# Top-k attention masks as a subtracted ramp: ScalarE makes it, GpSimd subtracts it, turned copies are relus

**Trace summary.** How to read it: one execution, slowest core, us unless ns; L and a number is a source line. 1 busy time by engine, 2 the same in 40 slices (tenths; PEclk the granted TensorE clock), 3 DMA queues, 4 the chain that set the end, 5 groups by cost and what they waited for, 6 DMA issues and landing times.

```text
span 1214.1 us, 19552 instructions
## 1 busy us (share of the span) xinstructions
PE 1182.4 (97%) x6644; PEld 1061.5 (87%) x6644; DVE 893.9 (74%) x1551; ACT 696.0 (57%) x1252; POOL 658.1 (54%) x402
## 2 busy tenths in 40 slices
PE   5888999999999999999999999999999999999998
PEld 5777989899999998999889999999999988998877
DVE  7999997988988951456756665656565648887876
ACT  7777766677777654442343333333333337887776
POOL 4867876565666668753497666666666630000000
PEclk8899999999999999999999999999999999999999
DMA  8034334243342332332232232222222122222230
GB/s 183 26 93 153 106 104 148 70 130 103 104 139 72 113 104 88 122 113 72 92 115 96 70 95 69 95 69 88 61 94 69 44 77 71 70 74 84 87 130 36
DMA packets 148391, 113.16 MB, mean 93 GB/s; under 512 B 30688, under 2 KB 122848, under 8 KB 148320
## 3 DMA queue, kind: packets, MB, share of 16 engines
q1 hardware_dynamic: 148320, 112.24, 29.8%
HBM read 105.14 MB, written 7.08 MB: 92 GB/s over the span
## 4 chain that ended last, share of the span: by engine, by line
PE 87%; DVE 11%; issue 2%; ACT 0%; POOL 0%; DMA 0%; DVEq 0%
PE ps L1106 17%; PE ps L935 15%; PE ps L948 15%; PE ps L1167 14%; PE ps L1292 8%; PE ps L1236 8%; DVE top L1771 5%; DVE work L1773 5%; PE ps L820 3%; PE ps L800 2%; PE ps L764 2%; PE ps L815 1%; PE ps L1048 0%; PE ps L1226 0%; PE ps L751 0%
## 5 line engine op out<-in xcount | busy, mean ns | idle before, releaser
L2203 POOL TENSOR_TENSOR w_lo<-w_raw,w_hi 128x1024 fp32r<-128x1024 f32 x90 | 219.2, 2435 | 130.5 <-ACT w_hi L1319 67.0
L1319 ACT ACTIVATE w_hi<-w_raw 128x1024 fp32r<-128x1024 f32 (+1 forms) x172 | 179.8, 1046 | 0.6 <-DMA w_raw<-in_k 0.6
L1771 DVE MAX8 top<-work 128x8 f32<-128x576 f32 x216 | 152.2, 746 | 0.0
L935 PE MATMUL ps<-x_hi,w_hi 128*128 128x384 f32 (+3 forms) x384 | 128.7, 335 | 1.2 <-POOL x_lo L2198 0.9
L935 PE MATMUL ps<-x_hi,w_lo 128*128 128x384 f32 (+3 forms) x384 | 127.4, 332 | 0.0
L935 PE MATMUL ps<-x_lo,w_hi 128*128 128x384 f32 (+3 forms) x384 | 127.2, 331 | 0.0
L1928 DVE SCALAR_TENSOR_TENSOR h_lo<-m_r,h_hi 128x384 fp32r<-128x384 f32 x96 | 115.7, 1207 | 1.2
L2246 POOL TENSOR_TENSOR w_lo<-w_raw,w_hi 128x1024 fp32r<-128x1024 f32 x24 | 58.0, 2417 | 108.0 <-ACT w_hi L1319 108.0
L1106 PE MATMUL ps<-w_hi,h_lo 128*128 128x512 f32 x296 | 116.2, 392 | 0.0
L1106 PE MATMUL ps<-w_lo,h_hi 128*128 128x512 f32 x296 | 116.0, 392 | 0.0
L1106 PE MATMUL ps<-w_hi,h_hi 128*128 128x512 f32 x296 | 115.4, 390 | 0.0
(11 more groups left out here) (212 smaller groups left out, 3279.3 us busy)
## 6 DMA issues: line engine op xcount, KB each, us to landing
w_raw<-in_moe_w SPq DMA_DIRECT2D x288, 256.0 KB, 2.9
w_raw<-in_moe_w_in SPq DMA_DIRECT2D x32, 256.0 KB, 2.7
w_raw<-in_moe_w_out SPq DMA_DIRECT2D x32, 256.0 KB, 3.0
spill<-y_out SPq DMA_DIRECT2D x5, 768.0 KB, 4.5
y_in<-spill SPq DMA_DIRECT2D x5, 768.0 KB, 4.4
vones<-in_v SPq DMA_DIRECT2D x8, 256.0 KB, 5.6
q_parts<-in_q SPq DMA_DIRECT2D x8, 256.0 KB, 4.1
out<-acc SPq DMA_DIRECT2D x8, 256.0 KB, 2.8
```

What stands on the lines that cost most here:

```text
L935: last = nc.tensor.matmul(ps[:, bank, 0:w], wt[:, s, 0, c * P:(c + 1) * P], xt[:, c, token:token + w], start=(n == 0), stop=(n == len(term ...
L1319: return nc.scalar.activation(dst, src, ACT.Copy)
L1771: last = v_.max(top[:, b, op // 2, :], src)
L2203: g_.tensor_tensor(w_lo[:, s, :, :].rearrange("p a n -> p (a n)"), w_raw[:, s, :, :].rearrange("p a n -> p (a n)"), w_hi[:, s, :, :].rearr ...
```

**Old kernel.**

| what | value |
|---|---|
| median of three runs | 1217.52 us (1215.28 to 1217.56) |
| the profiled execution | 1215.87 us, span 1214.1 us |
| busy in the span: TensorE (PE), VectorE (DVE), ScalarE (ACT), GpSimd (POOL) | 97%, 74%, 57%, 54% |
| chain that ended last | PE 87%, DVE 11%, issue 2% |
| busy us from 80 to 100 us: PE, DVE, ACT, POOL | 20.00, 20.00, 13.45, 12.51 |
| busy us from 100 to 120 us: PE, DVE, ACT, POOL | 16.95, 19.93, 15.77, 16.24 |
| busy us from 140 to 160 us: PE, DVE, ACT, POOL | 19.29, 19.93, 14.88, 12.28 |

**Task.**

```python
# attention: B, H, S, D = 2, 8, 576, 64; its output feeds two feed-forward layers
scores = scale * np.matmul(q, k.transpose(0, 1, 3, 2))
kth = np.partition(scores, -32, axis=-1)[..., -32:-31]
scores = np.where(scores >= kth, scores, -1000000000.0)
attn = np.exp(scores - np.max(scores, axis=-1, keepdims=True))
attn = attn / (np.sum(attn, axis=-1, keepdims=True) + 1e-09)
x = np.matmul(attn, v)            # then regrouped to 1152 x 512
# mixture: P from exp(x @ w_gate), 8 rounds of row and column normalisation
for e in range(8):
    out += P[:, e:e + 1] * (np.maximum(x @ w1[e], 0.0) @ w2[e])   # 512 -> 1024 -> 512
h = out @ w_in                    # 512 -> 2048
g = h * np.tanh(np.log1p(np.exp(h)))
return g @ w_out
```

**Patch.** Write t for the threshold, the 32nd largest score of a row, and s for a score. ScalarE makes t times 2 to the power 80 for the pair's two heads, and then overwrites each head's scores with relu(2^80 (t - s)), which is zero where the score is kept and very large where it is not. GpSimd subtracts this once from the exponentials. The two copies of turned exponentials (of every tile) become relus, which make zero of the negative entries. ScalarE's new instructions stand at the start of each even step, ahead of the copy of the turned exponentials of head h-4, and wait for the last MAX8 of both heads. The even heads of the third tile go from VectorE to GpSimd.

```diff
--- before.py
+++ after.py
@@ -121,6 +121,7 @@
         vones = sb("vones", [P, B, KC, H, DV], where=early)
         late_q = sb("late_q", [P, 2, 2, P], F32R, where=early)
         negmax = sb("negmax", [P, 4], where=early)
+        big_t = sb("big_t", [P, 4], where=early)
         o_sb = sb("o_sb", [P, H, DV], where=early)
         rsum = sb("rsum", [P, H], where=early)
         rinv = sb("rinv", [P, H], where=early)
@@ -166,7 +167,7 @@
         id_zero, consts, v_ones, acc_zero = sem("id_zero"), sem("consts"), sem("v_ones"), sem("acc_zero")
         k_tr, k_copied, q_tr, q_copied = sem("k_tr"), sem("k_copied"), sem("q_tr"), sem("q_copied")
         s_ready, s_copied, topk = sem("s_ready"), sem("s_copied"), sem("topk")
-        chosen, pool_masked = sem("chosen"), sem("pool_masked")
+        threshold, below, pool_masked = sem("threshold"), sem("below"), sem("pool_masked")
         nm_ready, e_ready, p_tr, pt_copied = sem("nm_ready"), sem("e_ready"), sem("p_tr"), sem("pt_copied")
         pv_done, o_copied, r_sum, r_inv = sem("pv_done"), sem("o_copied"), sem("r_sum"), sem("r_inv")
         xn_done, x_tr, x_copied, x_split = sem("xn_done"), sem("x_tr"), sem("x_copied"), sem("x_split")
@@ -202,7 +203,8 @@
         OPS = 2 * ROUNDS
         MASKED = OPS - 1
 
-        POOL_ALL, POOL_TILES = MIX - 2, MIX - 1
+        POOL_ALL, POOL_TILES = MIX - 1, MIX - 1
+        BIG = 2.0 ** 80
 
         def pool_masks(T, h):
 
@@ -220,6 +222,10 @@
             else:
                 before = (T * NPAIR + h // 2) * 2 * OPS - pool_masks(POOL_TILES, 0)
             return before + 2 * op + h % 2 + 1 + TWO
+
+        def pool_pairs(T, h):
+
+            return T * NPAIR + h // 2
 
         def wait_masked(engine, T, h):
 
@@ -1406,11 +1412,25 @@
                 nc.scalar.activation(e_sb[:, h % 4, :], score_tile(T, h), ACT.Exp,
                                      bias=negmax[:, h % 4:h % 4 + 1], scale=SCALE).then_inc(e_ready, 1)
 
+            def masks_below(T, h):
+
+                heads = [k for k in (h, h + 1) if by_pool(T, k)]
+                if not heads:
+                    return
+                act.wait_ge(topk, topk_value(T, h + 1, OPS - 2))
+                at = h % 4
+                nc.scalar.mul(big_t[:, at:at + 2], top[:, at:at + 2, ROUNDS - 1, 7], BIG).then_inc(threshold, 1)
+                act.wait_ge(threshold, pool_pairs(T, h) + 1)
+                for k in heads:
+                    b = k % 4
+                    nc.scalar.activation(s_sb[:, b, :], s_sb[:, b, :], ACT.Relu, bias=big_t[:, b:b + 1],
+                                         scale=-BIG).then_inc(below, 1)
+
             def probs_copied(T, h):
                 act.wait_ge(p_tr, head(T, h) + 1 + E_BUFS)
-                last = copy(pT[:, h % 2, :, :].rearrange("p c n -> p (c n)"), ps[:, PT_BANK, :])
+                last = nc.scalar.activation(pT[:, h % 2, :, :].rearrange("p c n -> p (c n)"), ps[:, PT_BANK, :], ACT.Relu)
                 if h % 2 == 1:
-                    last = copy(p_rest[:, :], ps[:, O_BANK, 0:P])
+                    last = nc.scalar.activation(p_rest[:, :], ps[:, O_BANK, 0:P], ACT.Relu)
                 last.then_inc(pt_copied, 1)
 
             def output_copied(T, h, reused=True):
@@ -1476,6 +1496,8 @@
                 for h in range(H):
                     late, late_on = (T - 1, before) if h < 4 else (T, True)
                     expert, f = chunk_at(T, h)
+                    if late_on and h % 2 == 0:
+                        masks_below(late, (h - 4) % H)
                     if not early and h % 2 == 0 and (h > 0 or not isinstance(T, int) or T > MIX):
                         output_copied(T - 1 if h <= 4 else T, (h - 5) % H)
                     if isinstance(T, int) and (T, h) == (1, 6):
@@ -2279,12 +2301,9 @@
             def mask(T, h):
 
                 b = h % 4
-                pool.wait_ge(topk, topk_value(T, h, OPS - 2))
                 pool.wait_ge(e_ready, head(T, h) + 1)
-                g_.tensor_scalar(s_sb[:, b, :], s_sb[:, b, :], top[:, b, ROUNDS - 1, 7:8], None,
-                                 ALU.is_ge).then_inc(chosen, 1)
-                pool.wait_ge(chosen, pool_masks(T, h) + 1)
-                g_.tensor_tensor(e_sb[:, b, :], e_sb[:, b, :], s_sb[:, b, :], ALU.mult).then_inc(pool_masked, 1)
+                pool.wait_ge(below, pool_masks(T, h) + 1)
+                g_.tensor_tensor(e_sb[:, b, :], e_sb[:, b, :], s_sb[:, b, :], ALU.subtract).then_inc(pool_masked, 1)
 
 
             pair_low(1)
@@ -2317,21 +2336,25 @@
             for h in range(4, H):
                 mask(1, h)
             normalised(1, 0)
+            mask(2, 0)
             mask(2, 1)
             normalised(1, 1)
             queries_low(3)
             split_lo(0, 0)
             x_low(1)
             split_lo(1, 1)
+            mask(2, 2)
             mask(2, 3)
             chunk_a(*chunk_at(2, 5))
             chunk_a(*chunk_at(2, 6))
             hidden_low(*chunk_at(2, 7))
+            mask(2, 4)
             mask(2, 5)
             split_lo(4, 0)
             hidden_low(*chunk_at(3, 0))
             split_lo(5, 1)
             hidden_low(*chunk_at(3, 1))
+            mask(2, 6)
             mask(2, 7)
             split_lo(6, 2)
             chunk_a(*chunk_at(3, 2))
```

**After the run.** New time over old: 1.030, so slower.

The changed kernel takes 1252.52 us (median of 5 runs, 1251.31 to 1254.94) against 1216.15 us in the runs of before: 36.4 us more, a ratio of 1.030 with a 95% interval of 1.0288 to 1.0312. The direction was forecast. The time lies outside the range of 1212 to 1240 us, and the loss is almost four times the 9 us that were summed up.

A forecast was written before the change was run, and what follows sets the result against it. The prediction took VectorE's search for the 32 largest scores and TensorE together to bound roughly the first 150 us, then TensorE alone. It summed 5 + 8 - 4 = 9 us of loss to 1226 us, range 1212 to 1240 us.

The forecast's parts named there:

- The direction: Whole kernel: predicted slower, chance 0.66, against faster 0.24 and within 0.2% 0.10.
- the 9 us that were summed up: Whole kernel: net loss from 5 us in the second tile plus 8 us in the third, less 4 us returned.
- The stall of one hand-over: Between head pairs: ramps behind the earlier pair's output copy make TensorE's next transposes start some 2.2 us later.
- Some is absorbed by slack of the first tile: First tile: its slack takes up some of the stalls; the sum gave this tile no loss.
- 5 us forecast: Second tile: loss from four pairs of heads at 1.3 us each.
- 8 us less 4 us given back forecast: Third tile: four pairs lose about 2 us each, net of existing idle time; 3 to 4 us are returned.
- The 4 us given back: Third tile: four masks of 1.18 us each leave VectorE's chain, counted as a gain of 3 to 4 us.
- The rival of the prediction: Whole kernel: hidden slack in TensorE's order absorbs stalls, shorter VectorE chain wins, 1213 us; chance of faster 0.24.

**Why the direction was right and the size wrong.**

**The cause.** ScalarE works in program order, and the changed kernel puts the ramps of a pair of heads behind the copy of the output of the pair before, in the same order. That copy waits for the value products of the pair before. GpSimd's subtraction waits for the ramps, and TensorE's next transposes wait for the subtraction. Before the change GpSimd made its masks beside all this. With the ramps moved ahead of that copy, and nothing else changed, the kernel took 1223.09 us in place of 1252.52 us; the kernel before takes 1216 us. So 29.4 of 36.4 us are the order. The other way round, the kernel before with no ramp at all, but with GpSimd's masks (1.72 us and 1.40 us) made to wait for a 0.2 us instruction at that place, took 1257.86 us. The trace shows the place of the loss: at the twelve hand-overs from one pair of heads to the next in the first three tiles, TensorE is idle for 29.7 us in all, where it was 1.0 us before, and 8.5 us with the ramps moved ahead.

**The stall of one hand-over: right.** The prediction worked out that the transposes start some 2.2 us later in each pair of the second tile. From the start of the value products to the next transposes it was 2.64 us before and is 4.97 us after, so 2.3 us. The second tile's four hand-overs take 0.1, 2.3, 2.2 and 4.1 us longer than before, 2.2 us on average. One term in it was too small: the ramp was taken at 0.66 us, the time of a copy, and its median is 0.774 us. The Trainium skill, page "ScalarE: Activation LUTs", section "What ACT_TABLE_LOAD costs", says that an activation whose bias is read from a column costs about 280 ns plus 0.833 ns an element, against 186 ns plus the same with immediates. For 576 elements that makes an estimate of 760 and 666 ns; the trace agrees, with 774 ns for the ramp and 659 ns for the copy.

**"Some is absorbed by slack of the first tile": this step failed most.** The sum gave the first tile no loss. It lost 14.2 us, the most of the three. From the start of the kernel to the end of that tile TensorE was idle for 20.2 us before the change, but never at the hand-overs from one pair to the next: it waited at other places, and that idle time took nothing off the new stalls. The three hand-overs inside the first tile now have 4.41, 3.39 and 3.23 us of idle time, and TensorE is idle for 31.3 us up to the end of the tile. At 38.88 us the transposes start behind 4.41 us of idle time; before, the same ones started at 35.54 us with none. These stalls are also longer than the 2.2 us that were worked out for the second tile, because ScalarE has other copies around the output copy there: the products end at 34.48 us and the ramps start at 36.46 us. With the ramps moved ahead of the output copy this first hand-over keeps 4.10 us of idle time, as seven other copies still stand ahead of the ramps.

**The second tile: 5 us forecast, 13.2 us measured.** The sum took 1.3 us a pair after a stall of 2.2 us had been worked out, and did not say what takes the rest. Nothing took it: the four hand-overs take 8.6 us longer in all. The other 4.6 us lie between them. TensorE is busy in this tile for 44.9 us in place of 39.3 us on the same work, at a granted clock of 0.90 in place of 1.00. Nor was VectorE's search a cover for the stall. Late transposes make late copies of turned exponentials, behind which the score copies stand in ScalarE's order, and VectorE's wait for scores went from 2.7 us to 38.2 us in the first 200 us, up to 4.5 us at a time. That VectorE's late start then delays the next pair is read from this order; no run tested it alone.

**The clock was left out of the sum.** In the stretches with the new waits TensorE's granted clock is lower, and the work between the waits takes longer as well. The granted clock was 0.50 from 40 to 60 us (0.83 before), 0.85 from 80 to 100 us and about 0.91 from there to 160 us (1.00 before). The four transposes at 38.88 us took 1.09 us, at 0.50 from 39 to 41 us; before they took 0.61 us, at 1.00. Over the whole span the same 6644 matrix instructions are busy for 1192.6 us in place of 1182.4 us: of the 35.6 us more, 10.2 us are longer busy time and 25.4 us are idle time. The Trainium skill, page "TensorE: Matmul & The Clock Gate", section "What's actually happening", says that the clock has a level of 1.2 GHz for an engine that idled and one of 2.4 GHz for a busy one. The trace agrees, with only 0.50 and 1.00 granted and more of the 0.50 where TensorE waits more. How much of the loss would be left at a full clock was not tried.

**The third tile: 8 us less 4 us given back forecast, 8.4 us net measured.** The 8 us were about right: the four hand-overs here take 4.8, 2.6, 2.6 and 0 us longer, 10.0 us in all. The 4 us given back did not come. With the four even-head masks put back on VectorE, and all else as changed, the kernel took 1241.26 us, 11.3 us less. On VectorE they take its time, but VectorE has gone from 11% to 1% of the chain that ended last; on GpSimd they put the transposes of the even heads, which come first in each pair, into the loop. What the four masks off VectorE would be worth without the loop was not tried.

**The load: small, and not in the sum.** ScalarE's own added time counts for less than its place. The kernel before with about 1.7 us of added work per pair at the same place (three instructions in one pair, five in the others), for which nobody waits, took 1227.06 us, 11.1 us more, with VectorE waiting 12.1 us for scores in place of 2.7 us. TensorE had no idle time at the hand-overs then, and 8.6 us of the loss are longer busy time at a lower mean clock (0.983 against 0.992). In the changed kernel with its ramps moved ahead, 7.1 us are left, 5.1 us of them at the end of the first tile, where one hand-over still has 4.10 us of idle time. How the 7.1 us divide further, into ScalarE's busy time and the longer way to the masks, was not told apart. The 29.4 us and the 11.1 us add up to more than the whole loss of 36.4 us, so they are not shares of one sum.

**The rival of the prediction**, that hidden slack absorbs the stalls and the shorter VectorE chain wins at 1213 us, is out: the stalls were not absorbed, as the twelve hand-overs take 30.8 us longer and the whole kernel 36.4 us. No kernel of this study that kept the ramp was under 1221 us in any run.

**What to carry to other kernels.**

Before work moves to an engine that has time left, look at what stands ahead of it in that engine's order, and what that waits for. If it waits for the engine that needs the new result, the move closes a loop, and every link's time is paid once per round; here the same instructions cost 36.4 us at one place and 7.1 us a few lines earlier. Idle time of the waiting engine helps only if it lies at that very wait: 20.2 us of it elsewhere in the first tile took nothing off. When such a stall is sized, follow it once round the whole loop, and allow for TensorE's clock, and take nothing off without a row that shows it.

**What was not expected of the hardware.**

- Waits between pairs, the longest of them under 5 us, went with a granted clock of 0.69 from 20 to 40 us and of 0.50, the lower level, over all of 40 to 60 us (0.74 and 0.83 before), though TensorE was busy for 13.95 of those last 20 us.
- Twelve instructions of 0.2 us on two numbers per row, with a semaphore behind each, cost 41.9 us, more than the 36.4 us of the full change with its 23 ramps of 0.77 us; GpSimd's comparison of 1.72 us stands behind each of them.
- The relus in the copies of turned exponentials cost nothing: 596 ns against 598 ns for the plain copy (means from 20 to 240 us).
